# Attention before two feed-forward blocks: two-pass values, factors spread through DRAM, and one new order for all engines

### What does this kernel compute?

```python
scores = scale * q @ k.T                      # B, H, S, D = 4, 8, 576, 64, causal
a = exp(scores - max); a /= a.sum(-1)
local = a @ v
q_p = phi(q)                                  # where(q > 0, q, exp(q) - 1) + 1
mem_out = (q_p @ M_prev) / (q_p . z_prev)
g = sigmoid(beta)                             # one for each head
x = g * mem_out + (1 - g) * local             # 2304 tokens x 512
x = elu(x @ w_in1) @ w_out1                   # 512 -> 2048 -> 512
out = (h * relu6(h + 3) / 6) @ w_out2,  h = x @ w_in2
```

### What was edited?

- Values. The stationary tile becomes [high values | low values] of one head (`v_split`), so two passes, with high and with low probabilities, give the high part's product in partitions 0 to 63 and the low part's in 64 to 127. Each head has an accumulator bank of its own for queries 128 to 575 (`x_at`); `times_m` takes the memory in the same form, over 64 rows for each head. Query tile 0 of both heads is a job of its own, `first_rows`, in a place of the chunk ring (Q0), with the memory over all 128 rows.
- Sums. The two halves must be added: ACT copies the low half of queries 128 to 575 to SBUF (`low_rows`), DVE adds it to the high half (`sum_x`). For query tile 0 DVE does both the copy and the addition (`sum_first`). POOL multiplies by the factors (`store_x`).
- Factors. One transpose of nine columns in place of nine (chunk R, now in mid-ring). SP writes the nine rows to DRAM and reads them back broadcast over 64 partitions, in four DMAs (`spread_r`).
- Phi. POOL writes q + 1 (`phi_line`), DVE takes the maximum of that and min(exp, 1) in one step.
- Order. A new order on every engine, with a semaphore for each chunk and tile; the last pair has an order and banks of its own. Pairs go batch by batch. First weights are loaded at the start, and their tiles are prepared in groups 3 to 7; they no longer share their place in SBUF with attention's buffers.

```diff
     def ring_at(p, c):
-        return 512 * (4 + (CHUNKS_OF * p + c) % 2)
-
-    X_AT = 7 * 512 - X_CUT
+        if p == PAIRS - 1 and c in LAST_BANKS:
+            return 512 * LAST_BANKS[c]
+        if p == PAIRS:
+            return 512 * LAST_BANKS[C3]
+        return 512 * (4 + (len(RING) * p + RING.index(c)) % 2)
...
+            def spread_r(p):
+                sp.wait_ge(rounded[R], p + 1)
+                sp.dma_start(r_dram[p % 2], r_turned[0:2 * FULL + 1, :]).then_inc(r_sent, 16)
+                sp.wait_ge(r_sent, 16 * (p + 1))
+                if p >= 1:
+                    sp.wait_ge(x_stored, p)
+                for a in range(2):
+                    main = r_dram[p % 2, FULL * a:FULL * a + FULL].rearrange("i q -> (i q)").rearrange("(o x) -> o x", o=1)
+                    tail = r_dram[p % 2, 2 * FULL:2 * FULL + 1, REST * a:REST * a + REST]
+                    sp.dma_start(r_rows[D * a:D * a + D, 0:EDGE], main.to_broadcast([D, EDGE])).then_inc(r_loaded, 16)
+                    sp.dma_start(r_rows[D * a:D * a + D, EDGE:S], tail.to_broadcast([D, REST])).then_inc(r_loaded, 16)
...
+            for g in range(3, PAIRS + 4):
+                if is_pair(g - 4):
+                    spread_r(g - 4)
+                if 9 <= g < 9 + EARLY:
+                    load_weights(g - 9 + STAGES)
+                if is_pair(g - 1):
+                    load_qk(g - 1)
+                    load_nat(g - 1)
...
+            def low_vm(p):
+                u = p % 2
+                m_raw = nat[:, u, 2 * QT * P + P:NAT].rearrange("p (a d) -> p a d", a=2)
                 pool.wait_ge(vm_rounded, 2 * p + 2)
-                pool.tensor_tensor(m_lo[:, u, :], m_raw, m_hi.bitcast(F32)[:, u, :], ALU.subtract)
-                pool.tensor_tensor(v_placed(v_lo, u), v_all(nat, u), v_placed(v_hi.bitcast(F32), u), ALU.subtract).then_inc(vm_split, 1)
+                pool.tensor_tensor(m_split[:, u, :, 1], m_raw, m_split.bitcast(F32)[:, u, :, 0], ALU.subtract)
+                pool.tensor_tensor(v_split[:, u, :, :, 1], v_raw(u), v_split.bitcast(F32)[:, u, :, :, 0], ALU.subtract).then_inc(vm_split, 1)
+
+            def store_x(p):
+                at = x_all_at(p)
+                x = x_all[:, at:at + S]
+                pool.wait_ge(x_summed, p + 1)
+                pool.wait_ge(q0_summed, p + 1)
+                pool.wait_ge(r_loaded, 64 * (p + 1))
+                pool.tensor_tensor(x, x, r_rows[:, :], ALU.mult).then_inc(x_stored, 1)
...
+                for a in range(2):
+                    r = inv[:, u, 0:2 * FULL].rearrange("p (i a) -> p a i", a=2)[:, a]
+                    rest = rest_by[:, m, 0:FULL, a]
+                    pool.tensor_tensor(r_nat[:, u, FULL * a:FULL * a + FULL], r, rest, ALU.mult)
+                pool.tensor_tensor(r_nat[:, u, 2 * FULL:2 * FULL + 1], inv[:, u, 2 * LAST:2 * LAST + 1], rest_by[:, m, LAST, 0:1], ALU.mult).then_inc(r_ready, 1)
...
+            def phi_line(p):
+                u = p % 2
+                pool.wait_ge(nat_loaded[u], 16 * (p // 2 + 1))
+                if p >= 2:
+                    pool.wait_ge(turned[TAIL], p - 1)
+                q = nat[:, u, QT * P:2 * QT * P].rearrange("p (t c) -> p t c", t=QT)
+                pool.tensor_scalar(phi[:, u], q, 1.0, 1.0, ALU.add, ALU.mult).then_inc(phi_relu_done, 1)
...
+            for g in range(2, PAIRS + 3):
+                if is_pair(g - 6):
+                    store_x(g - 6)
+                if is_pair(g - 5):
+                    scale_phi(g - 5)
+                if is_pair(g - 3):
+                    phi_line(g - 3)
+                if is_pair(g - 4):
+                    low_vm(g - 4)
+                if is_pair(g - 3):
+                    phi_by_z(g - 3)
+                if 5 <= g < 5 + EARLY:
+                    lo_weights(w[:, g - 5], g - 5, g - 5)
+                if is_pair(g - 2) and g >= 3:
+                    scale_q(g - 2)
+                if is_pair(g - 3):
+                    round_vm(g - 3)
+                if is_pair(g - 4):
+                    factors(g - 4)
+
+            scale_phi(PAIRS - 2)
+            low_vm(PAIRS - 1)
+            store_x(PAIRS - 3)
+            factors(PAIRS - 1)
...
+                if s >= 2:
+                    pe.wait_ge(exp_done[ORDER[s - 2]], (1 if s == 2 else 2) * (p + 1))
+                elif p >= 1:
+                    pe.wait_ge(exp_done[ORDER[s + QT - 2]], 2 * p)
...
+                        pe.wait_ge(low_done[before], PAIRS)
+                    return
+
+                at = RING.index(c) - 2
+                before, q = RING[at], p if at >= 0 else p - 1
+                if before == Q0 and q >= 1:
+                    pe.wait_ge(q0_summed, q)
+                elif before == R and q >= 0:
+                    pe.wait_ge(rounded[R], q + 1)
+                elif before != Q0 and q >= 0:
+                    pe.wait_ge(low_done[before], q + 1)
 
...
-
-                        for a, rows in ((1, P), (0, D)):
-                            r = r_nat[:, u, 2 * i + a:2 * i + a + 1].to_broadcast([P, rows])
-                            mm = pe.transpose(ps[0:rows, at + P * i:at + P * i + P], r, ident[:, :])
...
+            def first_values(p, a):
+                u = p % 2
+                if a == 0:
+                    pe.wait_ge(low_done[C00], p + 1)
                     pe.wait_ge(vm_split, p + 1)
                     if p >= 1:
-                        pe.wait_ge(x_stored, p)
-                cuts = (0, X_CUT, S) if t == 0 else (P * t, S)
+                        pe.wait_ge(x_summed, p)
+                else:
+                    pe.wait_ge(low_done[C01], p + 1)
+                for part, pt in enumerate((pt_hi, pt_lo)):
+                    mm = pe.matmul(ps[:, x_at(a):x_at(a) + S - P], v_tile(u, a, 0), blocks(pt, a, 0, P, S), start=(part == 0), stop=False)
+                mm.then_inc(pv_done[0], 1)
+
+            def times_v(p, t):
+                u = p % 2
+                if t < LAST:
+                    pe.wait_ge(low_done[(C11, C2, C3)[t - 1]], p + 1)
                 for a in range(2):
-                    for lo, hi in zip(cuts, cuts[1:]):
-                        for part, (v, pt) in enumerate(((v_hi, pt_hi), (v_lo, pt_hi), (v_hi, pt_lo))):
-                            mm = pe.matmul(ps[:, X_AT + lo:X_AT + hi], v_tile(v, u, a, t), blocks(pt, a, t, lo, hi),
-                                           start=(a == 0 and t == 0 and part == 0), stop=False)
-                mm.then_inc(pv_done, 1)
+                    for part, pt in enumerate((pt_hi, pt_lo)):
+                        mm = pe.matmul(ps[:, x_at(a) + P * t - P:x_at(a) + S - P], v_tile(u, a, t), blocks(pt, a, t, P * t, S), start=False, stop=False)
+                mm.then_inc(pv_done[t], 1)
 
             def times_m(p):
                 u = p % 2
-                pe.wait_ge(pt_lo_done, LOS * p + LOS)
-                for lo, hi in ((0, X_CUT), (X_CUT, S)):
-                    for part, (m, ph) in enumerate(((m_hi, phi_t_hi), (m_lo, phi_t_hi), (m_hi, phi_t_lo))):
-                        mm = pe.matmul(ps[:, X_AT + lo:X_AT + hi], m[:, u, :], ph[:, lo:hi], start=False, stop=(part == 2))
-                mm.then_inc(pv_done, 1)
+                pe.wait_ge(low_done[TAIL], p + 1)
+                for part, ph in enumerate((phi_t_hi, phi_t_lo)):
+                    for a in range(2):
+                        d = slice(D * a, D * a + D)
+                        mm = pe.matmul(ps[:, x_at(a):x_at(a) + S - P], m_tile(u, a)[d], ph[d, P:S], start=False, stop=(part == 1))
+                mm.then_inc(memory_done, 1)
+
+            def first_rows(p):
+                u, at = p % 2, ring_at(p + 1, Q0)
+                chunk_free(p + 1, Q0)
+                for a in range(2):
+                    for part, pt in enumerate((pt_hi, pt_lo)):
+                        pe.matmul(ps[:, at + P * a:at + P * a + P], v_tile(u, a, 0), blocks(pt, a, 0, 0, P),
+                                  start=(a == 0 and part == 0), stop=False)
+                for part, ph in enumerate((phi_t_hi, phi_t_lo)):
+                    for a in range(2):
+                        mm = pe.matmul(ps[:, at + P * a:at + P * a + P], m_tile(u, a), ph[:, 0:P], start=False, stop=(a == 1 and part == 1))
+                mm.then_inc(q0_done, 1)
...
-                    if g == PAIRS and s >= 2:
-                        hidden(0, s - 2, 0)
-            times_v(PAIRS - 1, 4)
-            times_m(PAIRS - 1)
+            for g in range(2, PAIRS + 2):
+                if is_pair(g - 3):
+                    turn(g - 3, G)
+                    scores(g - 3, 0)
+                if is_pair(g - 4):
+                    times_m(g - 4)
+                if is_pair(g - 2):
+                    scores(g - 2, 4)
+                if is_pair(g - 4):
+                    first_rows(g - 4)
+                if is_pair(g - 3):
+                    turn(g - 3, C00)
+                if is_pair(g - 2):
+                    scores(g - 2, 3)
+                if is_pair(g - 3):
```

(166 more changed lines are left out.)

398 lines of the change are left out of this document (181 added, 217 removed).

### What did one profiled run look like?

How to read it: one execution, slowest core, us unless ns; L and a number is a source line. 1 busy time by engine, 2 the same in 40 slices (tenths; PEclk the granted TensorE clock), 3 DMA queues, 4 the chain that set the end, 5 groups by cost and what they waited for, 6 DMA issues and landing times.

```text
span 1121.1 us, 16386 instructions
## 1 busy us (share of the span) xinstructions
PE 1076.2 (96%) x6080; PEld 966.3 (86%) x6080; DVE 677.8 (60%) x1278; ACT 298.4 (27%) x737; POOL 192.5 (17%) x202
## 2 busy tenths in 40 slices
PE   5999999999889999999999999899999999999998
PEld 2667676676879999999999999898999999899997
DVE  5676766767388544545454468865656565565654
ACT  3666666666432212112121123301001010000100
POOL 3434434344265000000000025500000000000000
PEclk9999999999889999999999999999999999999999
DMA  4322121220134000000000014100000000000000
GB/s 162 119 97 101 52 101 56 98 101 20 38 113 132 1 1 1 0 0 0 0 0 0 0 37 131 57 1 13 15 0 28 0 28 0 0 28 0 28 0 28
DMA packets 16599, 44.56 MB, mean 40 GB/s; under 512 B 1968, under 2 KB 1968, under 8 KB 16560
## 3 DMA queue, kind: packets, MB, share of 16 engines
q1 hardware_dynamic: 16560, 44.05, 11.3%
HBM read 39.33 MB, written 4.72 MB: 39 GB/s over the span
## 4 chain that ended last, share of the span: by engine, by line
PE 89%; DVE 6%; issue 3%; ACT 1%; DMA 1%; SPq 0%; DVEq 0%
PE ps L473 35%; PE ps L494 18%; PE ps L486 17%; PE ps L450 8%; PE ps L384 3%; DVE pt_lo L751 2%; PE ps L379 1%; PE ps L459 1%; PE ps L428 1%; PE ps L418 1%; PE ps L387 1%; DVE x_all L795 1%; ACT r_rows L570 1%; PE ps L405 1%; DVE h_hi L824 1%
## 5 line engine op out<-in xcount | busy, mean ns | idle before, releaser
L473 PE MATMUL ps<-x_hi,w 128*128 128x384 f32 x1536 | 392.5, 336 | 0.0
L473 PEld LDWEIGHTS ps<-x_hi,w 128*128 128x128 f32 x1536 | 280.9, 189 | 7.4
L473 PE MATMUL ps<-x_lo,w 128*128 128x384 f32 x768 | 258.3, 336 | 0.0
L486 PE MATMUL ps<-h_hi,w 128*128 128x384 f32 x768 | 196.6, 336 | 6.0 <-DVE h_lo L826 6.0
L494 PE MATMUL ps<-w,h_hi 128*128 128x512 f32 x576 | 179.2, 392 | 3.1 <-DVE h_lo L826 3.1
L824 DVE CAST h_hi<-act_tmp 128x384 fp32r<-128x384 f32 x192 | 108.9, 567 | 100.9 <-PE ps L486 53.2
L486 PEld LDWEIGHTS ps<-h_hi,w 128*128 128x128 f32 x768 | 139.5, 189 | 7.0 <-DVE h_lo L826 7.0
L473 PEld LDWEIGHTS ps<-x_lo,w 128*128 128x128 f32 x768 | 144.7, 188 | 0.0
L296 POOL TENSOR_TENSOR w<-stage,w 128x1024 f32 (+1 forms) x32 | 77.7, 2436 | 358.3 <-ACT w L544 358.3
L486 PE MATMUL ps<-h_lo,w 128*128 128x384 f32 x384 | 129.0, 336 | 0.0
L494 PEld LDWEIGHTS ps<-w,h_hi 128*128 128x128 f32 x576 | 106.8, 188 | 22.1 <-issue 2.4
(11 more groups left out here) (110 smaller groups left out, 1233.8 us busy)
## 6 DMA issues: line engine op xcount, KB each, us to landing
nat<-nat_in SPq DMA_DIRECT2D x16, 768.0 KB, 5.4
qk<-qk_t SPq DMA_DIRECT2D x16, 608.0 KB, 3.8
stage<-w_in SPq DMA_DIRECT2D x32, 256.0 KB, 2.7
stage<-w_out SPq DMA_DIRECT2D x32, 256.0 KB, 2.9
out<-rows_out SPq DMA_DIRECT2D x18, 256.0 KB, 2.1
beta_sb<-beta SPq DMA_DIRECT2D x1, 4.0 KB, 6.5
```

The source lines that it names most:

```text
L473: mm = pe.matmul(ps[:, bank:bank + CHUNK], w[:, n, wp, 0, cols], xp[:, m, :], start=(m == 0 and part == 0), stop=(m == KM - 1 and part == 2))
L486: mm = pe.matmul(ps[:, Y_AT + 512 * m:Y_AT + 512 * m + CHUNK], w[:, n, wp, 1, cols], hp[:, n % 2, :], start=(n == 0 and part == 0), stop=( ...
```

### What were the times without the change?

| | |
|---|---|
| median of 3 runs | 1122.53 us (1120.88 to 1122.81) |
| profiled execution | 1122.92 us, span 1121.1 us |
| granted TensorE clock, mean | 0.993 |
| PE busy | 1076.2 us (96%) |
| DVE / ACT / POOL busy | 677.8 / 298.4 / 192.5 us |

### What was predicted before the run?

PE bounded the old kernel; in the new order DVE's 12.9 us plus waits give 15.0 a period. With the ends, full-pace output comes at 267.5 instead of 318.6 us: 1122.9 less 51 gives 1072 us, range 1052 to 1096.

### What happened to the run time?

Change in run time: -3.3%.

The changed kernel takes 1084.9 us (median of 4 runs, 1082.5 to 1085.1) against 1121.7: a ratio of 0.967 with a 95% interval of 0.965 to 0.969, 3.3% faster. The profiled execution took 1085.1 us, its span 1083.3 us.

What follows compares the result with a forecast made beforehand.

Steps and rivals of the forecast that it cites:

- Wait 3: On DVE, phi_of_q with two SBUF inputs is held by POOL's product of the low values: 1.1 us a period.
- the alternative 14.1: Period in us without phi_of_q's wait for POOL, against 15.0 with it.
- late by 0.2: Without phi_of_q's wait, times_m and the next pair's first scores come 0.2 us late for DVE's maximum.
- Waits 1 and 2: On DVE: 0.6 us before phi's subtraction; 0.15 each before C11 (PE's first values) and C2 (rounding of factors).
- The start: Up to pair 0's subtraction of C00: 24.3 us, with two maxima ahead of gates and phi.
- The drain: From the last pair's first transpose to output at full pace: 23.5 us, 2.5 of it DVE steps stretched by POOL.
- (a): Rival: POOL doesn't get in DVE's way, period 14.1, 1059 us, or 1044 without the other waits; chance 0.22.
- (b): Rival: in-order queues and the two-bank chunk ring cost 1.4 us more a pair, period 16.4, 1092 us; chance 0.23.
- (c): Rival: the factors' DRAM loop through SP, forecast 11.3 us and hidden, takes 18.8 and sets the period, 1125 us; chance 0.05.
- (d): Rival: memory halves run serially, half-width sums cost 2.6 us; 0.4 a pair on DVE, 1078 us; chance 0.5 together with forecast.

Runs made afterwards that it cites:

- the swap: Changed kernel with two POOL steps swapped, the low parts of the values ahead of phi's first step: 1079.9 us, period 15.29 us against 15.77.

### Why was the prediction right, and where it was short?

**Sign and stage: right, and the mechanism in the main.** All of the gain is in attention and its drain; the feed-forward blocks are unchanged. PE has less work, and DVE and its waits set the pace. How much of the gain the smaller work gave and how much the new order wasn't separated, except at the start (5 us) and for the copy on DVE (9 us lost). 1084.9 lies in the range of 1052 to 1096, but 13 us above the forecast, which is 37 us of gain instead of 50.

**PE.** The memory's four half-height matmuls were put at 0.6 us. They start at 161.84 and scores 4 follow at 162.44:

```profile
161.84 0.47 PE L552 MATMUL ps<-phi_t_hi,m_split 64*128 64x448 f32 x2
162.15 0.36 PE L552 MATMUL ps<-phi_t_lo,m_split 64*128 64x448 f32 x2
162.44 1.24 PE L459 MATMUL ps<-qk 128*128 128x288 f32 x4
163.52 0.19 PE L460 MATMUL ps<-mask_b,twice_b 128*128 128x64 bf16 x1
```

0.60 us, between the two bounds, so the halves overlap in part, and no gap stands before or behind them. PE's busy time fell by 2.2 us a period; I had said 2.8 by pitch. As the added matmuls show, this hardly matters in the changed kernel.

**DVE's work: right.** Sums of 448 columns on 64 partitions took 617 ns (0.62 forecast), those of 128 columns 284 (0.28), the copy 428 (0.41). Half the partitions cost the full price, as I chose without a row for it. Busy was 14.0, which is the 12.9 of the forecast with the 1.2 that phi_of_q stood still.

**Wait 3, phi_of_q beside the low values: right in place and size**, 1.23 for 1.1. By the Trainium skill (GPSIMD Engine Reference, section 1 Specifications), a DVE instruction with two SBUF inputs contends with POOL; the trace agrees. Instructions with one of their two inputs in PSUM kept their length beside POOL: C11's subtraction at 156.40 took 0.56 us beside the POOL product that runs from 156.50, and the 32 sums of 448 columns, some of them beside POOL, took 617 to 619 ns. But what it costs was read too simply. I gave 0.9 us of the period to it, with the alternative 14.1; the swap gave 0.48. The branch beside it, PE's way to scores 4, was in my walk as "late by 0.2"; it was late by 0.67.

**Waits 1 and 2: the terms that were mis-sized.** I had 0.6 before the phi subtraction and 0.15 each before C11 and C2; DVE's rows show 0.85, 0.41 and 0.24, together 0.6 us more. The terms that were too small are the hand-overs:

```profile
158.54 0.66 PE L519 MATMUL ps<-ident,phi 128*128 128x128 f32 x4 [0.17 <-DVE pt_lo L959]
159.24 0.60 ACT L743 ACTIVATE phi_t_hi<-ps 128x512 fp32r<-128x512 f32 x1 [0.47 <-PE ps L519]
```

I laid them out with pitches: 0.44 for four transposes and 0.2 to ACT, 0.5 for ACT's rounding, because the next ACT instruction starts that much later. The engine that waits needs the end of the instruction: 0.60 us and 0.03. With it, from C2's subtraction to the phi subtraction is 0.17 us to PE's start, 0.70 from there to ACT's start, 0.63 to DVE's start, 1.50 us for my 1.14, and 1.50 less the 0.65 beside it is the 0.85 seen. A pitch is the price on an engine that is full; a duration is the price on a path that hands over.

Adding up DVE's waits was itself the weaker step, since a wait that is in the sum need not be in the loop. Wait 1 isn't: with phi_of_q free of POOL, filling it with norms changed nothing (15.29 without and with it), and in the changed kernel phi_of_q was released by POOL's product, not by the phi subtraction. Along the path that ended last the 0.77 us go otherwise. From sum_first to the end of C2's subtraction I had 7.4 us and it was 7.85 (150.52 to 158.37), mostly wait 2; from there to the end of phi_of_q 4.8, and it was 5.0; the rest is 0.1. Where my walk was furthest off is its other case, without wait 3: 14.1 forecast, 15.29 measured. There the bound is PE's way from C2's subtraction to maximum 4: with the first swap it took 5.4 us (155.84 to 161.22), where my walk had 4.9 (13.2 less 1.1, plus 0.2, less 7.4).

**The ends.** The start was right within 1.2 us. The drain was 2.3 us too long: I had put 2.5 us on DVE steps stretched by POOL's products, and PE waited 0.74 and 3.10 us for them and then ran 3 us at the lower clock, a term that my sum doesn't have. That the drain would still wait for DVE's stretched steps was one of my signs of being wrong, and it came true. Start and drain together gave 14.3 us, 38% of the 37.8.

**Rivals.** (a) was wrong as a state of the changed kernel and, as an experiment, worth 0.5 us a period, not 0.9. (b) was the direction in which the forecast missed, by half of its amount. (c) was hidden, as its own sum of 11.3 us said. (d) did not occur.

### What carries over to other kernels?

When every engine has an order of its own, look for the loop: remove the longest wait in thought, and ask what is next beside it and by how much; only that difference can be gained. Two fixes in the same parallel branch give one gain (15.29 three times), a fix in each part of the loop gives both (14.83, 14.45). Sum work with pitches, but hand-overs with full durations. And see what a step on POOL is laid beside: for a DVE step with two SBUF operands, or a fast one with a single SBUF operand as in the drain, it is a wait that shows as a long instruction, never as idle time.

### What did the runs show of the hardware that I had not expected?

DVE and POOL hold each other off in both directions, and whichever started first kept the other out for nearly its whole instruction: POOL's product at 161.16 held phi_of_q from 161.33 (2.06 us for 0.82), and phi_of_q at 157.07 held the product from 157.10 (2.21 us for 1.55). 0.03 us of lead were enough.

A broadcast DMA from DRAM to 64 partitions occupied SP for 0.45 to 0.60 us to issue, where the load of q and k took 0.33:

```profile
157.07 0.45 SPq L284 DMA_DIRECT2D r_rows<-r_dram  x1
...
161.94 0.33 SPq L265 DMA_DIRECT2D qk<-qk_t  x1
```

Four of them are 2.4 us of SP's queue (157.07 to 159.44), where I had forecast 1.8; with the write in front it is 3.6 (from 155.84).

TensorE's clock fell to its lower level behind a wait of 3.10 us in the drain of the changed kernel (0.50 from 287.68 to 290.72), and behind one of 4.87 us in the kernel before (0.51 from 315.19 to 321.60). It stayed at 1.00 behind waits of 2.15 and 1.09 us in the kernel with the copy on ACT, but also behind one of 3.11 us in the changed kernel with 0.45 us more PE work. So the length of one wait alone doesn't tell.
